# Two-layer mixture of experts on one core: tiles of 256 rows for one expert become tiles of two 128-row units with an expert each

### What is the reference?

```python
# B, N, C = 2, 12288, 128; E, F = 8, 1024
x = attn(q, kv).reshape(B * N, C)        # 24576 tokens of 128 channels
def moe(x, logits, w1, w2):              # called twice, with router and weights of its own
    expert_idx = np.argmax(logits, axis=1)
    gate_w = softmax(logits)[np.arange(len(x)), expert_idx]
    for e in range(E):
        mask = expert_idx == e
        h = np.maximum(x[mask] @ w1[e], 0.0)
        out[mask] = gate_w[mask, None] * (h @ w2[e])
    return out
# layer 0: logits = x @ w_gate
# layer 1: logits = normalised(x) @ normalised(expert_emb).T / tau
```

### What does the change do?

A tile stays 256 rows, but is made of two units of 128 rows. The table has an entry for each unit (start of its rows, offset of its expert's weights), so that the two halves of a tile can belong to different experts. The number of tiles is 199 units / 2, rounded up: 100 in each layer. Each unit is loaded by a DMA of its own, TensorE loads two offsets for each tile, and the hidden matmuls are done for each unit by itself, with 128 columns instead of 256. The output matmuls were already one for each 128 rows; they now take their address from the unit's own offset.

```diff
-NT = TOKENS // TS + E - 1
+NT = -(-(TOKENS // P + E - 1) // SS)
...
-    k.tile_no = sb("tile_no", [P, 1])
+    k.unit_no = sb("unit_no", [P, SS])
...
-        did("passed", nc.vector.tensor_scalar(self.passed[:], self.ends[:], k.tile_no[:], None, ALU.is_le))
+        did("passed", nc.vector.tensor_tensor(self.passed[:], repeat_mid(self.ends[:], SS), repeat(k.unit_no[:], E),
+                                              ALU.is_le))
         did("expert", nc.vector.tensor_reduce(self.expert[:], self.passed[:], AX.X, ALU.add))
-        did("gone", nc.vector.tensor_tensor_reduce(out=self.weighted[:], in0=self.passed[:], in1=self.nt[:], scale=1.0,
-                                                   scalar=0.0, op0=ALU.mult, op1=ALU.add, accum_out=self.gone[:]))
+        did("weighted", nc.vector.tensor_tensor(self.weighted[:], self.passed[:], repeat_mid(self.nt[:], SS), ALU.mult))
+        did("gone", nc.vector.tensor_reduce(self.gone[:], self.weighted[:], AX.X, ALU.add))
...
     def pe_turn(self, pe):
         for c, name in enumerate(("start_min", "wexp")):
             self.steps.wait(pe, 0, name)
-            last = self.nc.tensor.transpose(self.turned[:, c * P:(c + 1) * P], self.columns[:, c:c + 1],
-                                            self.k.ident[:])
+            for i in range(c * SS, c * SS + SS):
+                last = self.nc.tensor.transpose(self.turned[:, i * P:(i + 1) * P], self.columns[:, i:i + 1],
+                                                self.k.ident[:])
...
@@ last_experts (first_experts is changed in the same way) @@
             def load(j, slot):
-                at = sp.value_load(k.tiles[0:1, 1, 0, bass.ds(j, 1)], min_val=0, max_val=ROWS - TS)
-                wait(sp, x_turned, j - 3)
-                wait(sp, noted, j - 3)
-                sp.dma_start(x[:, slot], region[bass.ds(at, TS), :].rearrange(
-                    "(p i) c -> p i c", i=SS)).then_inc(x_loaded[slot], 16)
+                for i in range(SS):
+                    at = sp.value_load(k.units[0:1, 1, 0, i, bass.ds(j, 1)], min_val=0, max_val=ROWS - P)
+                    if i == 0:
+                        wait(sp, x_turned, j - 3)
+                        wait(sp, noted, j - 3)
+                    sp.dma_start(x[:, slot, i, :], region[bass.ds(at, P), :]).then_inc(x_loaded[slot], 16)
...
             def take_offset(slot):
-                offsets[slot] = pe.snap(registers[slot], min_val=0, max_val=(E - 1) * WEXP)
+                offsets[slot] = [pe.snap(reg, min_val=0, max_val=(E - 1) * WEXP) for reg in registers[slot]]
 
             def load_offset(j, slot):
-                pe.reg_load(registers[slot], k.tiles[0:1, 1, 1, bass.ds(j, 1)])
+                for i in range(SS):
+                    pe.reg_load(registers[slot][i], k.units[0:1, 1, 1, i, bass.ds(j, 1)])
...
                 for f in range(FPB):
-                    for i, (wp, xp) in enumerate(((0, 0), (0, 1), (1, 0))):
-                        mm = nc.tensor.matmul(psH[:, p, f * TS:(f + 1) * TS],
-                                              W[:, bass.ds(at + ((FPB * p + f) * WBLK + wp * P), P)],
-                                              xT[:, par, xp, :], start=(i == 0), stop=(i == 2))
+                    for i in range(SS):
+                        for n, (wp, xp) in enumerate(((0, 0), (0, 1), (1, 0))):
+                            mm = nc.tensor.matmul(psH[:, p, f * TS + i * P:f * TS + (i + 1) * P],
+                                                  W[:, bass.ds(at[i] + ((FPB * p + f) * WBLK + wp * P), P)],
+                                                  xT[:, par, xp, i * P:(i + 1) * P], start=(n == 0), stop=(n == 2))
                 mm.then_inc(h_made, 1)
...
                         nc.tensor.matmul(psY[:, par, i * WBLK:(i + 1) * WBLK], hT[:, p, 0, s],
-                                         W[:, bass.ds(at + blk * WBLK, WBLK)], start=(p + f + i == 0), stop=False,
+                                         W[:, bass.ds(at[i] + blk * WBLK, WBLK)], start=(p + f + i == 0), stop=False,
                                          skip_group_check=True)
...
                         mm = nc.tensor.matmul(psY[:, par, i * WBLK:i * WBLK + C], hT[:, p, 1, s],
-                                              W[:, bass.ds(at + blk * WBLK, P)], start=False,
+                                              W[:, bass.ds(at[i] + blk * WBLK, P)], start=False,
```

More of the change, by code:

```diff
@@ L114, in allocate @@
     k.wback = sb("wback", [P, 2])
-    k.tiles = sb("tiles", [1, 2, 2, P], I32)
+    k.units = sb("units", [1, 2, 2, SS, P], I32)
     k.W = [sb("W0", [P, E * GEXP], F16), None]
@@ L305, in _ @@
                            allow_small_or_imprecise_dtypes=True).then_inc(masked, 1)
-            nc.gpsimd.iota(k.tile_no[:], [[0, 1]], base=0, channel_multiplier=1,
+            nc.gpsimd.iota(k.unit_no[:], [[1, SS]], base=0, channel_multiplier=SS,
                            allow_small_or_imprecise_dtypes=True).then_inc(masked, 1)
@@ L866 @@
 class TileTable:
-    STEPS = ["pads", "count", "up", "int", "shifted", "tiles", "ends", "passed", "expert", "gone", "nth", "offset",
-             "start", "start_min", "wexp", "rows"]
+    STEPS = ["pads", "count", "up", "int", "shifted", "units", "ends", "passed", "expert", "weighted", "gone", "nth",
+             "offset", "start", "start_min", "wexp", "rows"]
     def __init__(self, nc, ctx, k, name, layer, turned):
@@ L879, in __init__ @@
         self.ints, self.shifted = sb("ints", [P, E], I32), sb("shifted", [P, E], I32)
[L880 to L883, removed]
+        self.passed, self.weighted = sb("passed", [P, SS, E]), sb("weighted", [P, SS, E])
+        self.expert, self.gone, self.nth = sb("expert", [P, SS]), sb("gone", [P, SS]), sb("nth", [P, SS])
+        self.offset, self.start = sb("offset", [P, SS]), sb("start", [P, SS])
+        self.columns = sb("columns", [P, 2 * SS])
         self.pads = sb("pads", [P, E], I32)
@@ L898, in vec_make @@
         did("count", nc.vector.tensor_tensor(self.cnt[:], nxt, k.first_slot[:], ALU.subtract))
-        did("up", nc.vector.tensor_scalar(self.up[:], self.cnt[:], float(TS - 1), None, ALU.add))
+        did("up", nc.vector.tensor_scalar(self.up[:], self.cnt[:], float(P - 1), None, ALU.add))
         did("int", nc.vector.tensor_copy(self.ints[:], self.up[:]))
-        did("shifted", nc.vector.tensor_scalar(self.shifted[:], self.ints[:], TS.bit_length() - 1, None,
+        did("shifted", nc.vector.tensor_scalar(self.shifted[:], self.ints[:], P.bit_length() - 1, None,
@@ L902, in vec_make @@
                                                ALU.arith_shift_right))
-        did("tiles", nc.vector.tensor_copy(self.nt[:], self.shifted[:]))
+        did("units", nc.vector.tensor_copy(self.nt[:], self.shifted[:]))
         did("ends", nc.vector.tensor_tensor_scan(self.ends[:], self.nt[:], k.zero_e[:], 0.0, ALU.add, ALU.add))
-        did("passed", nc.vector.tensor_scalar(self.passed[:], self.ends[:], k.tile_no[:], None, ALU.is_le))
+        did("passed", nc.vector.tensor_tensor(self.passed[:], repeat_mid(self.ends[:], SS), repeat(k.unit_no[:], E),
+                                              ALU.is_le))
@@ L906, in vec_make @@
         did("expert", nc.vector.tensor_reduce(self.expert[:], self.passed[:], AX.X, ALU.add))
-        did("gone", nc.vector.tensor_tensor_reduce(out=self.weighted[:], in0=self.passed[:], in1=self.nt[:], scale=1.0,
-                                                   scalar=0.0, op0=ALU.mult, op1=ALU.add, accum_out=self.gone[:]))
-        did("nth", nc.vector.tensor_tensor(self.nth[:], k.tile_no[:], self.gone[:], ALU.subtract))
-        did("offset", nc.vector.tensor_scalar(self.offset[:], self.nth[:], float(TS), None, ALU.mult))
+        did("weighted", nc.vector.tensor_tensor(self.weighted[:], self.passed[:], repeat_mid(self.nt[:], SS), ALU.mult))
@@ L911, in vec_make @@
+        did("gone", nc.vector.tensor_reduce(self.gone[:], self.weighted[:], AX.X, ALU.add))
+        did("nth", nc.vector.tensor_tensor(self.nth[:], k.unit_no[:], self.gone[:], ALU.subtract))
+        did("offset", nc.vector.tensor_scalar(self.offset[:], self.nth[:], float(P), None, ALU.mult))
         did("start", nc.vector.scalar_tensor_tensor(out=self.start[:], in0=self.expert[:], scalar=float(CAP),
                                                     in1=self.offset[:], op0=ALU.mult, op1=ALU.add))
-        did("start_min", nc.vector.tensor_scalar(self.columns[:, 0:1], self.start[:], float(E * CAP), None, ALU.min))
@@ L914, in vec_make @@
-        did("wexp", nc.vector.tensor_scalar(self.columns[:, 1:2], self.expert[:], float(E - 1),
+        did("start_min", nc.vector.tensor_scalar(self.columns[:, 0:SS], self.start[:], float(E * CAP), None, ALU.min))
+        did("wexp", nc.vector.tensor_scalar(self.columns[:, SS:2 * SS], self.expert[:], float(E - 1),
                                             float(EXP_SIZE[self.layer]), ALU.min, ALU.mult))
         dve.wait_ge(self.in_rows, 1)
```

(61 more changed lines are left out.)

### What does the profiler show before the change?

The page is one execution under the profiler, slowest core; times in us unless marked ns, Lnnn a source line. Parts: engine busy times, 40 slices in busy tenths (PEclk is TensorE's granted clock), DMA queues, the critical chain, the costliest instruction groups (busy, mean ns, idle before and its releaser), DMA issues. The chain is left out here.

```text
span 1907.8 us, 65072 instructions
## 1 busy us (share of the span) xinstructions
PE 1825.5 (96%) x18846; PEld 1630.8 (85%) x18847; DVE 1391.8 (73%) x3587; ACT 1237.0 (65%) x2907; POOL 791.6 (41%) x1114
## 2 busy tenths in 40 slices
PE   6899999999999899999999999994999999999998
PEld 5788888888888788888888888883999999999997
DVE  6689998789888437777778777774666676666665
ACT  1577777788887536777777666663555555555554
POOL 0023333366764423445445455545233333333333
PEclk9899999999999979999999999996999999999999
DMA  7022222233343221332232111111111111111111
GB/s 288 17 65 88 88 88 58 78 110 118 123 126 94 72 66 35 76 80 67 76 80 65 46 45 48 45 36 49 43 46 50 50 44 47 47 46 49 50 46 27
DMA packets 108697, 132.18 MB, mean 69 GB/s; under 512 B 16302, under 2 KB 86074, under 8 KB 108608
## 3 DMA queue, kind: packets, MB, share of 16 engines
q1 hardware_dynamic: 79232, 83.91, 15.8%
q0 software_dynamic: 19328, 38.19, 6.1%
q10 hardware_dynamic: 10048, 8.92, 1.7%
HBM read 90.41 MB, written 42.39 MB: 70 GB/s over the span
## 5 line engine op out<-in xcount | busy, mean ns | idle before, releaser
L2166 DVE SCALAR_TENSOR_TENSOR hT_l<-ps_hidden,hT_l 128x512 f16<-128x512 f32 x412 | 282.8, 688 | 183.3 <-ACT hT_l L2123 161.6
L2123 ACT ACTIVATE hT_l<-ps_hidden 128x512 f16<-128x512 f32 x412 | 240.1, 596 | 226.0 <-PE ps_hidden L2064 224.0
L1871 DVE SCALAR_TENSOR_TENSOR hT_l<-ps_hidden,hT_l 128x512 f16<-128x512 f32 x412 | 282.1, 685 | 134.0 <-ACT hT_l L1819 121.8
L2205 POOL DMA_INDIRECT out<-out_rows_l,out_slots_l x206 | 200.1, 971 | 379.9 <-DVE out_rows_l L2174 336.5
L1819 ACT ACTIVATE hT_l<-ps_hidden 128x512 f16<-128x512 f32 x412 | 245.0, 595 | 172.4 <-PE ps_hidden L1750 114.2
L2064 PE MATMUL ps_hidden<-xT_l,W 128*128 128x256 f16 x2472 | 338.8, 274 | 1.0 <-DVE xT_l L2152 1.0
L1750 PE MATMUL ps_hidden<-xT_l,W 128*128 128x256 f16 x2472 | 337.0, 273 | 1.1 <-DVE xT_l L1866 1.1
L1764 PE MATMUL ps_y<-W,hT_l 128*128 x1648 | 307.1, 279 | 7.4 <-DVE hT_l L1871 7.3
L2078 PE MATMUL ps_y<-W,hT_l 128*128 x1648 | 293.2, 273 | 1.0 <-DVE hT_l L2166 1.0
L714 POOL DMA_INDIRECT rows<-att_rows,att_slots x192 | 189.7, 988 | 234.9 <-ACT exps L1186 96.7
L1541 POOL DMA_INDIRECT rows<-grp_rows,grp_slots x206 | 206.0, 1000 | 188.0 <-ACT grp_rows L1489 76.5
(11 more groups left out here) (225 smaller groups left out, 2898.9 us busy)
## 6 DMA issues: line engine op xcount, KB each, us to landing
x_l<-rows SPq DMA_DIRECT2D x206, 130.0 KB, 2.1
w_chunk<-in_moe_w SPq DMA_DIRECT2D x34, 512.0 KB
W<-in_kv SPq DMA_DIRECT2D x24, 512.0 KB, 12.9
q<-in_q SPq DMA_DIRECT2D x48, 256.0 KB
size_chunk<-in_moe_w SPq DMA_DIRECT2D x18, 512.0 KB
w_chunk<-in_moe_w ACTq DMA_DIRECT2D x16, 512.0 KB, 3.9
rows<-grp_rows,grp_slots POOLq DMA_INDIRECT x206
out<-out_rows_l,out_slots_l POOLq DMA_INDIRECT x206
```

The costliest lines, as they stand in the source:

```text
L1871: nc.vector.scalar_tensor_tensor(out=hT[:, p, 1, :], in0=psH[:, (HP * h + p) % HB, :], scalar=0.0, in1=hT[:, p, 0, :], op0=ALU.max, op1=AL ...
L2123: nc.scalar.activation(hT[:, p, 0, :], psH[:, p, :], ACT.Relu).then_inc(h_high, 1)
L2166: nc.vector.scalar_tensor_tensor(out=hT[:, p, 1, :], in0=psH[:, p, :], scalar=0.0, in1=hT[:, p, 0, :], op0=ALU.max, op1=ALU.subtract).then ...
```

### How fast was the old version?

| | us |
|---|---|
| median of 3 runs | 1909.48 (1905.46 to 1911.23) |
| the profiled execution's own time | 1909.56 |
| its span | 1907.8 |
| TensorE busy, matmuls | 1825.5 (96%) |
| TensorE busy, weight loads | 1630.8 (85%) |
| VectorE / ScalarE / GpSimd busy | 1391.8 / 1237.0 / 791.6 |
| mean granted clock of TensorE | 0.976 |

### Faster or slower?

The edit cost 22.8% of the run time.

The changed kernel takes 2,347.4 us (median of 10 runs, 2,341.7 to 2,350.5) against 1,912.2 us before (median of 10, 1,905.5 to 1,918.2): a ratio of 1.228, 95% interval 1.226 to 1.230. It is slower, as forecast, but by 435 us where 70 were forecast, and far outside the stated range.

A forecast was written before the change was run, and what follows sets the result against it. TensorE bounds both expert layers, and its sequencer was expected to decide: 200 tiles x 6.2 us = 1,240 us against 1,166 gives +74 us. Forecast 1,980 us, 8 in 10 between 1,888 and 2,100; slower 0.70.

The forecast's parts named there:

- TensorE bounds the expert layers, and six tiles fewer are worth 34 us: Both expert layers: TensorE busy 566.62 of 567.00 us in the second; six tiles fewer at 5.66 us save 34 us.
- A hidden matmul of 128 columns costs 2 to 4 ns more than half a long one, 10 to 19 us in all: Hidden matmuls: 24 of 256 columns become 48 of 128; the 24 more add 10 to 19 us over 200 tiles.
- The sequencer decides, and its operations double: TensorE's sequencer: 16 hidden and 8 output address operations and one load in a tile become 32, 16 and two.
- The forecast's aside: Output matmuls: if their two passes don't share addresses, 24 rather than 16 operations more, and the time is worse.
- A tile takes 6.2 us: Sequencer time for a changed tile: 3.5 hidden, 1.6 output, 0.6 loads, 0.5 waits and transposes, against 5.5 us of matmuls.
- Today it is about half, so it hides.: Kernel before: the sequencer's work for a tile is about half the estimated 6.2 us, hidden behind the matmuls.
- The strongest way to the other side: TensorE's sequencer: costs overlap, it stays ahead of the matmuls, time 1,890 us; faster by over 0.3% was given 0.24.
- Loads of half a size and the table chain cost next to nothing: Tile loading: the longer table chain adds under 1 us; two loads of half a size are hidden by the ring.

The follow-up runs named there:

- run 56: Not a run label: verb and number in "run 56 ns apart", the distance between starts of 128-column matmuls, each with its own weight load.

### Why was the prediction right on the direction and wrong on the size?

The main cause: TensorE's sequencer has more to do for a tile than its matmuls take. Every new weight address that comes from a register costs an operation on the sequencer, and with two experts in a tile there are 48 of them instead of 24, and two register loads instead of one. A tile of layer 1 takes 8.02 us instead of 5.49, a tile of layer 0 8.00 instead of 5.83, and that growth, over 100 tiles instead of 103, is the 435 us. Taking the second unit's addresses and their register load away, with all else of the change left in place, gave 1,965.9 us instead of 2,347.4. Adding 16 address operations and one register load to a tile of the old kernel, with nothing else changed, took it from 1,907.8 to 2,172.3 us.

Point by point:

- **TensorE bounds the expert layers, and six tiles fewer are worth 34 us.** Right: between two kernels that both have short hidden matmuls and one weight offset for a tile, going from 103 to 100 tiles in each layer gave 30 us (1,995.9 to 1,965.9).
- **A hidden matmul of 128 columns costs 2 to 4 ns more than half a long one, 10 to 19 us in all.** The term was near the mark for the matmuls themselves: they start 56 ns apart instead of 109, 3 ns more for two, 7 us in each layer. But the shape alone, in the kernel before, cost 81 us (1,995.9 against 1,914.5 on the same chip). The prediction missed that short matmuls also shorten the work that lies queued ahead of TensorE, since the sequencer was at most 16 pairs of weight load and matmul ahead in either kernel: its median lead in layer 1 fell from 0.64 to 0.29 us, and in layer 0 the waits of output matmuls for VectorE's low part went from 7.3 to 43.9 us. That the first causes the second was not tried by itself.
- **The sequencer decides, and its operations double.** Right, and the counts too: 32 and 16 address operations and two loads in a tile, 24 operations more. (The forecast's aside, that unshared output addresses would make it 24 more rather than 16, miscounts: the two output passes share them, and it is 24.) With 16 hidden and 16 output operations, 32 and 8, and 32 and 16, a tile of layer 1 took 6.14, 7.06 and 8.02 us: 0.12 us for each, whether it serves a hidden or an output matmul.
- **A tile takes 6.2 us.** Here the prediction failed. Its terms were 3.5 us for the hidden operations, 1.6 for the output ones, 0.6 for the loads and 0.5 for the rest. Measured in the changed kernel's trace, operations start 0.124 us apart, together with the one to three pairs of weight load and matmul between them: 32 make 4.0 and 16 make 2.0. A register load holds the sequencer for 0.46 us with its own address operation, not for the 0.30 that its row shows: 0.92. That leaves 8.02 - 6.87 = 1.15 us for semaphore waits, loop and bookkeeping, more than twice what was allowed. By this count each term was 13% to 130% too small, and all erred the same way; 1.8 us in each of 200 tiles are 364 us, of a miss of 367.
- **"Today it is about half, so it hides."** It hides, but it was not about half, and this hid the danger. By the same prices the old tile needs 24 x 0.124 = 3.0, 0.46 for its load and 1.15 for the rest: an estimate of 4.6 us of 5.5. That is a reserve of about 0.9 us, and 24 more operations and a second load need 3.4 us. The old kernel with two registers leads to nearly the same: its tile of 6.96 us less 16 operations and a load (2.4 us) leaves 4.5.
- **The strongest way to the other side: the costs overlap and the sequencer stays ahead.** It did not: in the changed kernel the weight load behind an output address operation starts 0.095 us after that operation in the median, so nothing is queued and every operation is paid in full. The 1,890 us were out of reach in any case: with the sequencer's work for a tile as it was before the change, the short matmuls alone still left the kernel at 1,965.9 us.
- **Loads of half a size and the table chain cost next to nothing.** They stayed in the kernel with one shared offset, whose tile is as long as with short matmuls alone (5.74 and 5.72 us).

Open: the price of the second register load by itself, since the kernel meant to show it lost the load when it was built; and how much of the 81 us for short matmuls is the shorter lead and how much the order of the blocks.

### What carries over to other kernels?

Before more, smaller matmuls are given addresses from registers, add up what TensorE's sequencer has to do for one round of the loop, as distances between the starts of its operations and not as their durations, and set the sum against the matmuls' time. A full TensorE row does not tell how near the sequencer is to being the limit; the lead between an address operation and the weight load behind it does. If a tile is to have two experts, let matmuls share computed addresses, since here eight operations more in a tile cost 0.96 us, 96 us over the 100 tiles of a layer, while the three tiles saved in a layer are worth about 15 us. Sharing addresses is not enough by itself here: with one offset for both units the kernel still took 1,965.9 us against 1,914.5 before, because of the shorter matmuls.

### What did the runs show of the hardware?

- An address operation that the trace shows with 46 ns holds the sequencer for about twice that: the weight load behind it starts 95 ns after it began in the median (85 at the least), and operations with one to three matmul pairs between them start 124 ns apart, once the sequencer has no lead. The Trainium skill (Perfetto Trace Analysis, section Sequencer-only Instruction (DRAIN, etc)) says that for such instructions only the execution is shown, and fetching, waiting and the passing on of semaphores are not; by that rule a row of them has to be read by its distances, and this trace agrees, 46 ns against 95.
- Matmuls of 128 columns, each with a weight load of its own, run 56 ns apart for whole blocks at the full granted clock (1.00 in the windows of layer 1): two take 112 ns where one of 256 columns takes 109, so the additional weight load costs 3 ns at most.
- Idle time of TensorE put down to "issue" is small in sum even when the sequencer is the limit: 50.0 us in layer 1's hidden matmuls of the changed kernel, of 237 us lost. The rest is hidden in busy time, since each matmul's modelled span (219 to 228 ns) covers the gap to the next.
- The sequencer's lead had a bound in pairs: in the kernel before, with short hidden matmuls and with one shared offset, up to 16 pairs of weight load and matmul lie between an address operation and its weight load, and never more.
